# Windowed attention ahead of a gated expert network: another order of the attention steps, the outputs in two PSUM banks, and another order of the loads

### Which function is being tuned?

```python
# attention: q, k, v are (4, 8, 576, 64); x = softmax(mask(q k^T / 8)) v
rel = pos[:, None] - pos[None, :]
mask_plain = (rel >= 0) & (rel < 32)                         # heads 0 to 3: the last 32 keys
mask_dil = (rel >= 0) & (rel < 128) & (rel % 4 == 0)         # heads 4 to 7: every 4th of the last 128
scores = np.where(mask, np.matmul(q, k^T) / 8, -1e9)
x = np.matmul(softmax(scores), v)                            # as 2304 tokens x 512
# feed-forward: w_in is 512 x 2048, w_out 2048 x 512
h = x @ w_in
x = (h * np.cos(h)) @ w_out
# 8 experts of 512 x 1024 and 1024 x 512, the best two of each token by noisy logits
noisy = x @ w_gate + np.log1p(np.exp(x @ w_noise)) * noise
out[mask] += top2_w[mask] * (np.maximum(x[mask] @ w1[e], 0) @ w2[e])
```

### Which lines change?

The loop body on TensorE becomes: units, values of three steps back, scores, units, transposes of two steps back, units, by a table that says which units are turned where. The weighed values are written to banks 4 and 5, each followed by its own semaphore, so that VectorE can copy out the first half early. The second batch of q and k is loaded in halves, and the scores of a step wait only for those halves that it reads. The loads stand in one list; three of the four loads of w_in stand behind all loads of q and k. The rounding of w_in moves to steps 10 to 15, and VectorE makes half of its low parts.

```diff
-        psO = ps[:, 4, :]
+        psO = [ps[:, 4 + n, 0:2 * P] for n in range(2)]
...
-        UNITS0 = tuple((g, sub) for sub in range(2) for g in (0, 2, 1, 3))
+        HALVED = 2 * PAIRS
+        UNITS = ([(g, sub) for sub in range(2) for g in (0, 2, 1, 3)] + [(g, 0) for g in (4, 6, 5, 7)] +
+                 [(g, 1) for g in (5, 4, 6, 7)] + [(g, sub) for g in (9, 8, 11, 10, 13, 12, 15, 14) for sub in range(2)])
+        TURNS = {2: ((), (), (8,), (9,)), 3: ((10, 11), (), (), ()), 4: ((), (12,), (13,), ()), 5: ((), (14,), (15,), ()),
+                 6: ((), (16,), (17,), (18,)), 7: ((), (19,), (20,), (21,)), 8: ((), (22,), (23,), ()),
+                 9: ((), (24,), (25,), ()), 10: ((), (26,), (27,), ()), 11: ((), (28,), (29,), ()), 12: ((), (30,), (31,), ())}
 
         def unit_index(g, sub):
-            return UNITS0.index((g, sub)) if g < PAIRS else 2 * g + sub
+            return UNITS.index((g, sub))
+
+        def units_at(s, place):
+            return [UNITS[n] for n in TURNS[s][place]] if s in TURNS else []
+
+        def units_ready(s):
+            b, t = blocks_of(s)[-1]
+            return 2 * PAIRS * b + (2 * PAIRS if b >= 2 or (t + 1) * QB > FB else PAIRS)
...
-        AHEAD = 3
+        AHEAD = 2
...
-        W_STEPS = (2, 3, 5, 6, 8, 9, 11, 12)
-        X_STEP = STEPS - DC
+        W_STEPS = (10, 11, 13, 13, 14, 14, 15, 15)
+        X_STEPS = (16, 16, 17, 17)
+        W_POOL = CHUNKS // 2
+
+        def chunks_at(s):
+            return [n for n in range(CHUNKS) if W_STEPS[n] == s]
+
+        def split_at(s):
+            return [d for d in range(DC) if X_STEPS[d] == s]
...
+            def load_half(n):
+                g, sub = UNITS[n]
+                if sub == 0 and before_in_slot(g) is not None:
+                    sp.wait_ge(kt_done, unit_index(before_in_slot(g), 1) + 1)
+                load_raw(sp, g, q, 0, sub)
+                load_raw(sp, g, k, 64, sub)
...
-            for g, sub in UNITS0[PAIRS:]:
-                load_raw(sp, g, q, 0, sub)
-            load_qk(PAIRS)
+            for n in range(PAIRS, 2 * PAIRS):
+                load_half(n)
+            load_half(8)
+            load_half(9)
+            load_half(10)
+            load_half(11)
             load_near(0)
             load_far(0)
-            load_qk(PAIRS + 1)
+            load_half(12)
+            load_half(13)
             load_far(1)
-            load_qk(PAIRS + 2)
+            load_half(14)
+            load_half(15)
             load_far(2)
+            load_qk(9)
+            load_near(1)
+            load_far(3)
+            load_qk(8)
+            load_far(4)
+            load_qk(11)
+            load_far(5)
+            load_qk(10)
+            load_far(6)
+            load_qk(13)
+            load_far(7)
             load_w(0)
-            LOADS = {0: 7, 2: 8, 3: 9, 5: 11, 6: 10, 7: 13, 8: 12, 9: 15, 10: 14}
-            for s in range(STEPS):
-                if s in LOADS:
-                    load_qk(LOADS[s])
-                if 1 <= s < STEPS - 2:
-                    load_far(s + 2)
-                if s in (1, 9, 13):
-                    load_near((1, 9, 13).index(s) + 1)
-                if s in (1, 4, 6):
-                    load_w(1 + (1, 4, 6).index(s))
-                if s == 7:
-                    sp.dma_start(small[:], const_part("iota", "one")).then_inc(cst, 16)
-                    sp.dma_start(bf_raw[:], const_part("before", "ones")).then_inc(cst, 16)
+            load_qk(12)
+            load_far(8)
+            load_near(2)
+            load_qk(15)
+            load_far(9)
+            load_far(10)
+            load_qk(14)
+            load_w(1)
+            load_w(2)
+            load_far(11)
+            load_w(3)
+            load_near(3)
+            for s in range(12, STEPS):
+                load_far(s)
+            sp.dma_start(small[:], const_part("iota", "one")).then_inc(cst, 16)
+            sp.dma_start(bf_raw[:], const_part("before", "ones")).then_inc(cst, 16)
...
-                ready = PAIRS if s < 2 else 2 * PAIRS * (blocks[-1][0] + 1)
+                ready = units_ready(s)
...
-                if s >= 2:
-                    pe.wait_ge(o_evac, s - 1)
+                if s >= 1:
+                    pe.wait_ge(o_evac, s)
...
-                if s < STEPS - 1:
-                    pe.wait_ge(pt_evac, s + 2)
-                else:
-                    pe.wait_ge(o_evac, s)
                 pe.wait_ge(pt_evac, s + 1)
                 pe.wait_ge(pt_evac_b, s + 1)
                 for b in sorted({b for b, _ in blocks}):
@@ -828,13 +867,14 @@
                 for cell in range(2):
                     for a, (b, t) in enumerate(blocks):
                         for e in range(2):
-                            x = nc.tensor.matmul(psO[e * D:(e + 1) * D, cell * P + a * QB:cell * P + (a + 1) * QB],
+                            x = nc.tensor.matmul(psO[0][e * D:(e + 1) * D, cell * P + a * QB:cell * P + (a + 1) * QB],
                                                  near_val[b % 2][0:KEYS, 2 * cell + e, t, :],
                                                  probT[s % 2][a][0:KEYS, PAIRS * e + cell, :], start=True, stop=True)
+                x.then_inc(pv_near, 1)
...
-            for g, sub in UNITS0[:PAIRS]:
+            for g, sub in UNITS[:PAIRS]:
                 turn_qk(g, sub)
             scores(0)
             scores(1)
-            for g, sub in UNITS0[PAIRS:]:
+            for g, sub in UNITS[PAIRS:2 * PAIRS]:
                 turn_qk(g, sub)
-            for s in range(STEPS):
-                if s >= AHEAD:
-                    transpose_prob(s - AHEAD)
-                if pair_at(s) is not None:
-                    turn_qk(pair_at(s), 0)
+            for s in range(2, STEPS):
+                for g, sub in units_at(s, 0) + units_at(s, 1):
+                    turn_qk(g, sub)
+                if s == AHEAD + 1:
+                    scores(s)
                 if s >= AHEAD + 1:
                     weigh_values(s - AHEAD - 1)
-                if s >= 2:
+                if s != AHEAD + 1:
                     scores(s)
-                if pair_at(s) is not None:
-                    turn_qk(pair_at(s), 1)
-            transpose_prob(STEPS - 3)
-            pe.wait_ge(wlo_done, CHUNKS)
+                for g, sub in units_at(s, 2):
+                    turn_qk(g, sub)
+                transpose_prob(s - AHEAD)
+                for g, sub in units_at(s, 3):
+                    turn_qk(g, sub)
+            weigh_values(STEPS - 3)
+            transpose_prob(STEPS - 2)
+            pe.wait_ge(wlo_done, W_POOL)
+            pe.wait_ge(wlo_dve, CHUNKS - W_POOL)
             pe.wait_ge(exp_done, STEPS - 1)
             first(0, 0)
-            weigh_values(STEPS - 4)
-            transpose_prob(STEPS - 2)
+            weigh_values(STEPS - 2)
+            transpose_prob(STEPS - 1)
             first(0, 1)
-            weigh_values(STEPS - 3)
-            transpose_prob(STEPS - 1)
+            weigh_values(STEPS - 1)
             first(0, 2)
-            weigh_values(STEPS - 2)
-            weigh_values(STEPS - 1)
 
             tile(0)
...
-            for s in range(STEPS):
-                if s >= 2:
-                    exps(s - 1, 0)
-                if s >= AHEAD:
-                    copy_prob(s - AHEAD)
-                if pair_at(s) is not None:
-                    copy_q(pair_at(s), 0)
-                if s >= 2:
-                    exps(s - 1, 1)
-                if pair_at(s) is not None:
-                    copy_q(pair_at(s), 1)
-                if s in W_STEPS:
-                    round_w(W_STEPS.index(s))
-                if s == X_STEP:
+            for s in range(2, STEPS):
+                for g, sub in units_at(s, 0) + units_at(s, 1):
+                    copy_q(g, sub)
+                exps(s - 1, 0)
+                exps(s - 1, 1)
+                for g, sub in units_at(s, 2):
+                    copy_q(g, sub)
+                copy_prob(s - AHEAD)
+                for g, sub in units_at(s, 3):
+                    copy_q(g, sub)
+                for n in chunks_at(s):
+                    round_w(n)
+                if s == X_STEPS[0]:
                     act.wait_ge(o_evac, last_step(0) + 1)
-                    act.wait_ge(wlo_done, CHUNKS)
-                if s >= X_STEP:
-                    split_x(0, (s - X_STEP,))
+                    act.wait_ge(wlo_done, W_POOL)
+                    act.wait_ge(wlo_dve, CHUNKS - W_POOL)
+                for d in split_at(s):
+                    split_x(0, (d,))
             exps(STEPS - 1, 0)
-            copy_prob(STEPS - 3)
             exps(STEPS - 1, 1)
...
+            def low_w(n):
+                dve.wait_ge(whi_done, n + 1)
+                d, cols = w_chunk(n)
+                nc.vector.tensor_tensor(win[1][:, d, cols], w_raw[:, n // 2 % TB, n % 2, :], win[0][:, d, cols],
+                                        ALU.subtract).then_inc(wlo_dve, 1)
+
             def copy_o(s):
```

(134 more changed lines are left out.)

### What does the profiler show before the change?

One profiled execution on the slowest core, in us unless ns is written; L12 is line 12 of the kernel. 1 busy time (PEld: TensorE's weight loads), 2 busy tenths in 40 slices (PEclk: granted clock), 3 DMA queues, 4 the chain that ended last, 5 costly groups with the idle time before them and its releaser, 6 DMA issues. The chain is left out here.

```text
span 1024.8 us, 18871 instructions
## 1 busy us (share of the span) xinstructions
PE 976.9 (95%) x6776; PEld 862.5 (84%) x6776; DVE 558.7 (55%) x1162; ACT 435.0 (42%) x1020; POOL 354.4 (35%) x380
## 2 busy tenths in 40 slices
PE   4778799999999999999999999999999999999998
PEld 3656689888988889889898878999898989999896
DVE  3466567657667576576576763424444444424322
ACT  3686655563454454454636533313232333323211
POOL 0566677412222222222123274234151514233241
PEclk8598999999999999999999999999999999999999
DMA  9983137200000000002305253445253432444040
GB/s 189 219 185 95 19 97 229 100 2 1 31 1 0 31 1 0 31 1 65 131 1 184 95 176 91 142 142 168 108 177 122 158 140 84 144 147 156 32 117 29
DMA packets 77992, 98.41 MB, mean 96 GB/s; under 512 B 39043, under 2 KB 49923, under 8 KB 77920
## 3 DMA queue, kind: packets, MB, share of 16 engines
q1 hardware_dynamic: 64208, 65.11, 21.7%
q0 software_dynamic: 10000, 31.15, 9.7%
q10 hardware_dynamic: 3712, 1.18, 0.5%
HBM read 79.35 MB, written 20.07 MB: 97 GB/s over the span
## 5 line engine op out<-in xcount | busy, mean ns | idle before, releaser
L2025 POOL TENSOR_TENSOR g_lo<-gate,g_hi 128x384 fp32r<-128x384 f32 x95 | 97.5, 1027 | 282.7 <-ACT g_hi L1289 282.7
L1349 ACT ACTIVATE uh_hi<-ps 128x306 fp32r<-128x306 f32 (+1 forms) x112 | 47.8, 426 | 275.1 <-PE ps L205 275.1
L203 PE MATMUL ps<-ux_hi,w_lo 128*128 128x306 f32 (+1 forms) x448 | 135.9, 303 | 0.8 <-DVE uh_lo L1733 0.8
L204 PE MATMUL ps<-ux_lo,w_hi 128*128 128x306 f32 (+1 forms) x448 | 136.5, 305 | 0.0
L205 PE MATMUL ps<-ux_hi,w_hi 128*128 128x306 f32 (+1 forms) x448 | 136.0, 303 | 0.0
L203 PE MATMUL ps<-x_hi,w_lo 128*128 128x384 f32 x384 | 134.3, 350 | 0.2
L204 PE MATMUL ps<-x_lo,w_hi 128*128 128x384 f32 x384 | 129.7, 338 | 0.0
L205 PE MATMUL ps<-x_hi,w_hi 128*128 128x384 f32 x384 | 129.6, 338 | 0.0
L1733 DVE SCALAR_TENSOR_TENSOR uh_lo<-ps,uh_hi 128x306 fp32r<-128x306 f32 (+1 forms) x112 | 53.2, 476 | 136.3 <-ACT uh_hi L1349 135.5
L203 PE MATMUL ps<-w_hi,g_lo 128*128 128x512 f32 x288 | 114.0, 396 | 0.5 <-DVE g_lo L1694 0.5
L205 PE MATMUL ps<-w_hi,g_hi 128*128 128x512 f32 x288 | 114.1, 396 | 0.0
(11 more groups left out here) (252 smaller groups left out, 2013.0 us busy)
## 6 DMA issues: line engine op xcount, KB each, us to landing
xT<-in_w SPq DMA_DIRECT2D x32, 1024.0 KB, 5.9
out<-table SPq DMA_DIRECT2D x18, 256.0 KB, 4.0
y_rows<-y_sb SPq DMA_DIRECT2D x6, 768.0 KB, 4.0
y_sb<-in_w_out SPq DMA_DIRECT2D x16, 256.0 KB, 3.1
near_val<-in_v SPq DMA_DIRECT2D x4, 576.0 KB, 7.8
w_raw<-in_w_in SPq DMA_DIRECT2D x4, 512.0 KB, 5.2
y_sb<-in_w_in SPq DMA_DIRECT2D x8, 256.0 KB, 3.0
far_val<-in_v SPq DMA_DIRECT2D x12, 128.0 KB, 4.3
```

The costliest lines, as they stand in the source:

```text
L203: nc.tensor.matmul(psum, s_lo, m_hi, start=start, stop=False)
L204: nc.tensor.matmul(psum, s_hi, m_lo, start=False, stop=False)
L1349: nc.scalar.activation(u_h[0][:, f, piece_at[piece]], psH[:, f % 2, 0:PIECE[piece]], ACT.Relu).then_inc(u_hhi, 1)
L2025: nc.gpsimd.tensor_tensor(g2[1][:, f % 2, :], gate[:, f % 2, :], g2[0][:, f % 2, :], ALU.subtract).then_inc(glo_done, 1)
```

### How fast was the old version?

| | |
|---|---|
| median of three runs | 1027.03 us |
| the profiled execution | 1026.5 us, span 1024.8 us |
| busy over the span | TensorE 95%, VectorE 55%, ScalarE 42%, GpSimd 35% |
| TensorE busy, 0 to 31 us | 13.30 of 31 us |
| TensorE busy, 31 to 91 us | 48.64 of 60 us |
| TensorE busy, 91 to 113 us | 14.67 of 22 us |
| TensorE busy, 150 to 175 us | 25.00 of 25 us |

### Faster or slower?

The edit cost 1.3% of the run time.

The changed kernel took 1038.57 us (median of four runs, 1036.74 to 1043.38) against 1027.51 us before on the same chip: ratio 1.013, 95% interval 1.0093 to 1.0168. By the medians it is slower by about 11 us, where 11 to 12 us less were forecast. The profiled execution took 1038.92 us, span 1037.1 us.

A forecast was written before the change was run, and what follows sets the result against it. The first 125 us, where TensorE is not full, were taken as bounded by loop start, loads and copy waits; 12 us at the unit steps' end, plus 1.5, minus 3, plus about 1 in the tail, gave 1015.5 us, range 1008 to 1024.

The forecast's parts named there:

- The loop starts 10 us sooner: Loop start on TensorE: third step's scores, at 30.95 us, come ahead of the second batch's units, about 10 us sooner.
- The loads allow it: Loads up to 91 us: with 1.5 MB of weights moved back, about 14.6 MB remain, near 77 us at 190 GB/s.
- the steps that turn units keep the 10 us: Eleven unit-turning steps, 60 us before, keep the gained 10 us and little more, ending at 79 instead of 91 us.
- Units fill the waits for the copied probabilities: TensorE's loop: units now stand in the gaps where values waited 9.4 us for copied probabilities.
- The last five steps gain 0.3 us each: Last five steps, 4.4 us each before: some 0.3 us gained each, as banks 4 and 5 stay shared; 1.5 in sum.
- The w_in copies cost about 1 us in each of steps 13 to 15: Steps 13 to 15: w_in copies cost about 1 us each, 3 in the sum, eating up the last steps' gain.
- The way to the other side: Slot wait or late weights at the first feed-forward product, with lower TensorE clock: about 1030 us; chance of slower 0.07.

### Why was the prediction wrong?

The forecast was 1015.5 us, 11 to 12 us faster; the kernel became about 11 us slower. **The main cause: the change made two costs of its own, which together are the whole slowdown.** Loading the second batch of q and k in halves, and moving some k loads from the ScalarE queue to the SyncE queue, filled the one queue with loads of half the size; and the work on w_in (rounding it into a high and a low part) was gathered in late steps, which became longer by it. With the loads put back whole the kernel took 1034.45 us, with the w_in work put back among the earlier steps 1032.7 us, with both 1027.89 us, against 1028.04 us for the kernel before beside them. So what is left of the change, the new order of the steps and of the list of loads with outputs in two banks, gained nothing; why not is shown only in part.

Point by point:

- *The loop starts 10 us sooner, as the third step's scores need only the first batch.* Right: those scores started at 20.78 us instead of 30.95 us, and the first scaling on GpSimd at 21.15 us instead of 29.33 us. But the lead was worth little: even with whole loads and early w_in, 8.6 us at the first scaling were 0.6 us at the third (40.57 against 41.19 us). In between TensorE waited 4.87 and 3.08 us for loads of the second batch, whose units the loop turns next.
- *The loads allow it: about 14.6 MB at 190 GB/s are there by 77 us.* This is the step that failed. It took the rate of the first 31 us of the kernel before for all the new loads, without asking how fast the queue would issue them. The SyncE queue needed a median of 0.62 us for a load of 64 or 80 KB and 0.64 us for one of 144 KB of a plain pair, so that halves went out at about half the rate: from 10 to 20 us the DMA moved 111 GB/s at 0.45 of its time, where it had moved 196 GB/s. The first load of the third batch's plain pairs left at 48.75 us instead of 36.42 us, and with the loads put back whole at 39.88 us. Where 14.6 MB were to be there by 77 us, 14.4 MB had moved by 91 us. The kernel before, with nothing added but the halves, became 4.9 us slower (1032.9 us); the k loads' change of queue was not tried alone.
- *So the steps that turn units keep the 10 us and end at 79 instead of 91 us.* Wrong even without the halves. In the changed kernel the last unit was turned at 95 us. With whole loads and early w_in it was at 91.5 us, the kernel was 2.2 us behind at the thirteenth step (step 12), and it took the same time as before. In 31 to 91 us its load queue stood 15.9 us waiting for a slot (a buffer for a raw pair) whose pair had not been turned yet, where it had stood 5.9 us before, and TensorE's waits for q and k were 8.2 us instead of 3.4 us, up to 4.4 us in one piece. With the loads of the last seven pairs left out of this kernel it took 1019.24 us, near the forecast. So these loads, with all that hangs on them, hold 8 to 9 us of this kernel. That their waits for slots are the main part is an argument; the loads' issue, their bytes and TensorE's clock changed with them, and the kernel before was not run without them.
- *Units fill the waits for the copied probabilities.* Right: these waits of TensorE fell from 9.4 to 3.6 us.
- *The last five steps gain 0.3 us each.* Right in size, once w_in is out of the way and the loads are whole: the four steps from step 12 to step 16 took 16.7 us instead of 18.3 us. But from step 12 to the first product of the feed-forward it was still 19.3 us, against 19.0 us before.
- *The w_in copies cost about 1 us in each of steps 13 to 15.* Mis-sized. From step 12 to the first product of the feed-forward the changed kernel needs 26.8 us, with w_in early 18.8 us, the kernel before 19.0 us: 8 us, not 3. VectorE's two low parts took 3.47 us and, a step later, 2.51 us, between a reciprocal and the copy of the outputs that TensorE waits for (3.09 us). ScalarE's two roundings, 1.14 us, stood ahead of the exponentials. The steps with this work took 6.6 and 6.4 us, with w_in early 4.2 us. With all low parts on GpSimd, and nothing else changed, the stretch took 23.5 us and the kernel 1035.68 us. In the long steps TensorE also ran slower: over the stretch its clock was granted at 0.72 of full speed, with w_in early at 1.00.
- *The way to the other side: the load queue stops on a slot, or late weights hold the first product, about 1030 us.* The first happened: from 31 to 91 us the queue of the changed kernel stood 11.6 us for slots, where it had stood 5.9 us. The second did not in this form: the first product followed directly on a transpose that had waited 1.58 us for GpSimd's scaling, not for weights. It was late because the steps ahead of it were long:

```profile
127.85 1.09 PE L854 MATMUL ps<-ident,prob 64*96 64x64 f32 x16 [1.58 <-POOL prob L2013]
128.87 0.69 PE L203 MATMUL ps<-x_hi,w_lo 128*128 128x384 f32 x1
```

The sum, in the profiled executions: 5.6 us lost up to step 12, 7.8 us from there to the first product, 1.1 us won behind it, which makes the 12.3 us between the spans of 1024.8 and 1037.1 us.

TensorE's clock went along with this and was not tested by itself. In 31 to 91 us it was granted at 0.73 of full speed in the changed kernel and 0.79 before, so more of the stretch ran at the lower of its two levels, 1.2 GHz; with the seven pairs not loaded, where TensorE waits less, it was 0.88. How much of the slowdown is the clock stays open.

The Trainium skill, "DMA: Bandwidth & Descriptors", section "Issuing engines are not separate DMA queues", says that issuing from several engines saves only the sequencer's time, which it calls usually small beside the transfer. No run here tests the first half by itself. The second does not hold for the halves: the 0.62 us for which the queue was held by 64 or 80 KB is more than the 0.3 to 0.4 us that these bytes take at the 196 GB/s of the kernel before.

### What carries over to other kernels?

Count the loads on a queue, not only the bytes: before a load is split, multiply the new number of loads by the queue's time for one, read from the trace, and compare it with what the bytes take. Before a rate is used in a sum, look whether the queue behind it stops, and on what; a start that is 8 us earlier was worth 0.6 us two steps later here, as the next steps waited for their loads. And work that is moved out of one stage is priced on the chain of the stage that receives it, on every engine it passes through: 3 us of copies by the forecast were 8 us here.

### What did the runs show of the hardware?

- A load of a plain pair of q or k held the SyncE queue 0.62 us (64 or 80 KB) or 0.64 us (144 KB), one of a dilated pair 0.44 us (72 or 144 KB): within a kind, the time did not follow the bytes.
- A low part of w_in, 128x512 with both inputs in SBUF, took VectorE 1.54 us in the mean, and GpSimd 1.27 us. While VectorE made them, GpSimd's scaling took 1.92 and 1.74 us instead of 1.47 us; with all low parts on GpSimd it took 1.46 to 1.47 us in the same steps. The Trainium skill, "SBUF — State Buffer", section "Who interferes with whom", says that a VectorE instruction with two SBUF inputs contends with a GpSimd instruction that reads SBUF; this case's trace agrees.
